# The token mixing between attention and the channel network: blocks turned by transposes, token sums taken with U stationary over 512 columns

**Trace summary.** One profiled execution on the slowest core, in us unless ns is written; L12 is line 12 of the kernel. 1 busy time (PEld: TensorE's weight loads), 2 busy tenths in 40 slices (PEclk: granted clock), 3 DMA queues, 4 the chain that ended last, 5 costly groups with the idle time before them and its releaser, 6 DMA issues.

```text
span 656.6 us, 12957 instructions
## 1 busy us (share of the span) xinstructions
PE 650.6 (99%) x4221; PEld 610.9 (93%) x4221; DVE 466.8 (71%) x820; ACT 418.7 (64%) x885; POOL 285.8 (44%) x339
## 2 busy tenths in 40 slices
PE   8999999999999999999999999999999999999997
PEld 8899999999999999999999999999999999999996
DVE  6899999999999996964444666444443478867655
ACT  7788888888888887754444454355443347556554
POOL 3556666555566433265555555777754100000000
PEclk9899999999999999999999999999999999999999
DMA  5665545455653331012222222212221212222422
GB/s 131 163 178 134 135 126 125 122 139 151 143 148 102 91 103 49 17 49 66 74 76 78 77 64 66 65 65 65 64 65 49 81 38 63 64 64 64 130 65 96
DMA packets 36382, 59.85 MB, mean 91 GB/s; under 512 B 7984, under 2 KB 14608, under 8 KB 36336
## 3 DMA queue, kind: packets, MB, share of 16 engines
q1 hardware_dynamic: 36112, 59.03, 32.9%
q10 hardware_dynamic: 224, 0.23, 0.1%
HBM read 36.72 MB, written 4.62 MB: 63 GB/s over the span
## 4 chain that ended last, share of the span: by engine, by line
PE 97%; DVE 2%; issue 0%; ACT 0%; DVEq 0%
PE psum L1753 20%; PE psum L1723 17%; PE psum L1685 11%; PE psum L1645 10%; PE psum L1611 10%; PE psum L1779 10%; PE psum L1623 10%; PE psum L1586 3%; PE psum L1803 2%; PE psum L1656 2%; PE psum L1566 1%; PE psum L1827 0%; DVE neg_max L1192 0%; PE psum L1598 0%; DVE probs_T_lo L1203 0%
## 5 line engine op out<-in xcount | busy, mean ns | idle before, releaser
L1203 DVE TENSOR_TENSOR probs_T_lo<-psum,probs_T_hi 128x384 fp32r<-128x384 f32 x192 | 97.6, 550 | 4.1 <-ACT probs_T_hi L798 4.0
L1192 DVE TENSOR_REDUCE neg_max<-psum 128x1 f32<-128x768 f32 x96 | 91.4, 953 | 9.6 <-PE psum L1611 6.4
L788 ACT ACTIVATE probs<-psum,neg_max 128x768 f32<-128x768 f32 x96 | 87.6, 913 | 4.3 <-DVE neg_max L1192 3.6
L1623 PE MATMUL psum<-identity,probs 128*128 128x128 f32 x576 | 79.9, 275 | 0.9 <-DVE probs_T_lo L1203 0.9
L1645 PE MATMUL psum<-probs_T_hi,v_parts 128*128 128x256 f32 x288 | 79.3, 305 | 0.0
L710 POOL TENSOR_TENSOR k_B<-rawB,q_B 128x512 fp32r<-128x512 f32 x32 | 41.6, 1301 | 71.0 <-ACT q_B L868 71.0
L1645 PE MATMUL psum<-probs_T_lo,v_parts 128*128 128x256 f32 x288 | 72.3, 280 | 0.0
L1611 PE MATMUL psum<-k_A,q_A 128*128 128x512 f32 x192 | 70.5, 370 | 0.5 <-ACT probs L788 0.5
L1623 PEld LDWEIGHTS psum<-identity,probs 128*128 128x128 f32 x576 | 65.9, 141 | 2.1 <-issue 1.6
L1611 PE MATMUL psum<-k_B,q_B 80*128 80x512 f32 x192 | 61.2, 342 | 0.0
L798 ACT CAST probs_T_hi<-psum 128x384 fp32r<-128x384 f32 x96 | 46.1, 480 | 23.0 <-PE psum L1623 21.9
(11 more groups left out here) (240 smaller groups left out, 1868.9 us busy)
## 6 DMA issues: line engine op xcount, KB each, us to landing
rawB<-in_moe_w_ch SPq DMA_DIRECT2D x32, 256.0 KB, 2.6
k_A<-qk_hi SPq DMA_DIRECT2D x30, 192.0 KB, 4.2
rawA<-in_moe_w_ch SPq DMA_DIRECT2D x16, 256.0 KB, 3.3
qk_raw<-in_moe_w_ch SPq DMA_DIRECT2D x16, 256.0 KB, 3.0
rawA<-in_moe_w_in SPq DMA_DIRECT2D x16, 256.0 KB, 2.7
rawB<-in_moe_w_out SPq DMA_DIRECT2D x16, 256.0 KB, 3.0
qk_raw<-in_q SPq DMA_DIRECT2D x16, 192.0 KB, 3.3
v_raw<-in_v SPq DMA_DIRECT2D x16, 192.0 KB, 2.4
```

The costliest lines, as they stand in the source:

```text
L788: nc.scalar.activation(probs[s][:], psum[:, s * 2 * BANK:s * 2 * BANK + S], ACT.Exp, bias=neg_max[:, i % 4:i % 4 + 1], scale=1.0, accum_ou ...
L1192: nc.vector.tensor_reduce(neg_max[:, i % 4:i % 4 + 1], psum[:, s:s + S], AX.X, ALU.max, negate=True).then_inc(maxed, 1)
L1203: nc.vector.tensor_tensor(lo[:, t0:t1, cols], bank(b, (t1 - t0) * P).rearrange("p (t n) -> p t n", n=P), hi[:, t0:t1, cols].bitcast(F32), ...
L1623: last = nc.tensor.transpose(psum[:, at:at + P], probs[i % 2][:, t * P:(t + 1) * P], identity[:])
```

**Timings so far.**

| | before |
|---|---|
| median of 3 runs | 657.21 us |
| the profiled execution | 658.42 us, span 656.6 us |
| TensorE busy | 650.6 us (99%) |
| VectorE busy | 466.8 us (71%) |
| ScalarE busy | 418.7 us (64%) |
| GpSimd busy | 285.8 us (44%) |
| chain that ended last | TensorE 97%, VectorE 2% |
| granted TensorE clock | 0.997 |

**Computes.**

```python
# attention (clustered, 2 batches x 8 heads, 768 tokens, 64 wide) gives x: [2, 768, 512]
xt = x.transpose(0, 2, 1)
h = xt @ U @ V                      # U: [768, 32], V: [32, 768]
u = x + h.transpose(0, 2, 1)
ch = np.maximum(u @ w_ch1, 0.0) @ w_ch2
x2 = u + ch
# second network, on x2
h2 = np.maximum(x2 @ w_in, 0.0)     # then a conv over 3 tokens, a sigmoid gate, and @ w_out
```

**Modification.** TensorE now turns the tiles in transposing mode against the plain identity. The token sums are taken apart from this, once per batch (`sum_low`): U's high and low parts (64 columns) are stationary, and the high and low parts of `x`, 512 channels wide, move through: 12 products a batch. GpSimd makes these parts head by head (`split_x`). ScalarE takes out one half of the sums (`rest_low`), VectorE adds the other (`add_low`), ScalarE writes two copies of the high part (`high_low`) and VectorE the low part (`low_low`). The eight `turn_low` and the small VectorE sums are gone, and the order of the blocks is new.

```diff
+            def split_x(g, par, b):          # GpSimd, after each head's three normalize
+                pool.tensor_copy(x_hi[b][:, :, cols], x[:, b, :, cols]).then_inc(x_split_hi, 1)
+                pool.wait_ge(x_split_hi, h + 1)
+                pool.tensor_tensor(x_lo[b][:, :, cols], x[:, b, :, cols], x_hi[b][:, :, cols].bitcast(F32),
+                                   ALU.subtract).then_inc(x_split, 1)
...
+            def rest_low(b):                 # ScalarE
+                act.wait_ge(low_summed, b + 1)
+                nc.scalar.copy(low_rest, psum[R:2 * R, 7 * BANK:7 * BANK + DM]).then_inc(low_rest_out, 1)
+            def high_low(b):                 # ScalarE
+                act.wait_ge(low_added, b + 1)
+                for part in (0, 2):
+                    nc.scalar.copy(low_T[b][part * R:(part + 1) * R, :], low_sum).then_inc(low_high, 1)
+            def add_low(b):                  # VectorE
+                dve.wait_ge(low_rest_out, b + 1)
+                nc.vector.tensor_tensor(low_sum, psum[0:R, 7 * BANK:7 * BANK + DM], low_rest, ALU.add
+                                        ).then_inc(low_added, 1)
+            def low_low(b):                  # VectorE
+                dve.wait_ge(low_high, 2 * b + 2)
+                nc.vector.tensor_tensor(low_T[b][R:2 * R, :], low_sum, low_T[b][0:R, :].bitcast(F32), ALU.subtract
+                                        ).then_inc(low_split, 1)
...
                     if j in (6, 8):          # VectorE, last head
                         add_parts(h, par, (j - 4) // 2)
-                    if last and j == 5:
-                        sum_low(0)
...
+                    if last and j == 8:
+                        add_low(0)
+                        low_low(0)
...
                 for t in range(NT):          # TensorE, mix_cross
-                    last = nc.tensor.matmul(mix_slot(i)[:, t // 3, t % 3, :], x[:, b, t, j * P:(j + 1) * P],
-                                            U_turn[:, t, :], start=(t % 3 == 0), stop=True, skip_group_check=True)
+                    last = nc.tensor.matmul(mix_slot(i)[:, t // 3, t % 3, :], x[:, b, t, j * P:(j + 1) * P], identity[:],
+                                            start=(t % 3 == 0), stop=True, is_transpose=True, skip_group_check=True)
...
+            def sum_low(b):                  # TensorE
+                pe.wait_ge(x_split, H * (b + 1))
+                for t in range(NT):
+                    for i, part in enumerate((x_hi, x_lo)):
+                        last = nc.tensor.matmul(psum[0:2 * R, 7 * BANK:7 * BANK + DM], U_parts[:, t, :], part[b][:, t, :],
+                                                start=(t == 0 and i == 0), stop=(t == NT - 1 and i == 1))
+                last.then_inc(low_summed, 1)
...
             def mix_back(i):
-                pe.wait_ge(low_taken, i + 1)
+                pe.wait_ge(low_split, b + 1)
...
                         weigh(h, par, 2, 1)  # TensorE, last head, j == 7
                         if last:
-                            turn_low(0)
+                            sum_low(0)
                     if j == 8:
                         if last:
                             mix_cross(2)
-                            turn_low(1)
                         turn_back(h, par, 2)
...
-            for i in range(NX - 1):
-                mix_back(i)
-                if i and i + 2 < NX:
-                    mix_cross(i + 2, banks=(0,))
-                if i:
-                    turn_low(i + 1)
-                if i and i + 2 < NX:
-                    mix_cross(i + 2, banks=(1,))
-                if i + 1 == UP_AT:
-                    up(0, 0, 0)
+            mix_back(0)
+            mix_back(1)
+            mix_cross(3)
+            mix_back(2)
+            mix_cross(4)
+            mix_back(3)
+            sum_low(1)
+            mix_cross(5)
+            mix_cross(6)
+            up(0, 0, 0)                      # waits for low_act of blocks 0 to 3
+            mix_back(4)
+            mix_back(5)
+            mix_back(6)
+            mix_cross(7)
             up(1, 1, 0, between=lambda: mix_back(NX - 1))
```

More of the change, by code:

```diff
@@ L129, in build @@
         UP_AT = NX - 2
-        U_turn = sb("U_turn", [P, NT, P + R])
+        U_raw = sb("U_raw", [P, NT, R])
+        U_parts = sb("U_parts", [P, NT, 2 * R], F32R)
         V_raw = sb("V_raw", [R3, S])
         V_parts = sb("V_parts", [R3, S], F32R)
-        low_sum = sb("low_sum", [P, R])
-        low_parts = sb("low_parts", [P, 3, R])
-        low_T = [sb(f"low_T{i}", [R3, P], F32R) for i in range(2)]
+        low_T = [m[0:R3, 0:DM] for m in qk_hi]
         act_hi = sb("act_hi", [P, B, KT, S], F32R)
         act_lo = sb("act_lo", [P, B, KT, S], F32R)
+        x_hi, x_lo = ([m[:, b, :, :].rearrange("p c n -> p (c n)").rearrange("p (t n) -> p t n", t=NT) for b in range(B)]
+                      for m in (act_hi, act_lo))
         x_flat = x[:].rearrange("p b t n -> p (b t n)")
@@ L198, in build @@
         gated = qk_scaled
+        low_rest, low_sum = qk_scaled[0:R, 0:DM], conv_all[0:R, 0:DM]
         kept = [gate[:, 0:HALF], gate[:, HALF:S], conv_all[:, 0:HALF]]
@@ L254, in build @@
         pair_done = sem("pair_done")
-        U_laid = sem("U_laid")
+        U_high = sem("U_high")
+        U_split = sem("U_split")
+        x_split_hi = sem("x_split_hi")
+        x_split = sem("x_split")
         V_high = sem("V_high")
@@ L259, in build @@
         low_summed = sem("low_summed")
+        low_rest_out = sem("low_rest_out")
+        low_added = sem("low_added")
         low_high = sem("low_high")
         low_split = sem("low_split")
-        low_turned = sem("low_turned")
-        low_taken = sem("low_taken")
         mix_up = sem("mix_up")
@@ L317, in mix_slot @@
             at = (i % 3) * 2 * BANK
-            return psum[:, at:at + 2 * BANK].rearrange("p (a n) -> p a n", a=2)[:, :, 0:3 * (P + R)].rearrange(
+            return psum[:, at:at + 2 * BANK].rearrange("p (a n) -> p a n", a=2)[:, :, 0:3 * P].rearrange(
                 "p a (t n) -> p a t n", t=3)
-        def low_at(i):
-            return 7 * BANK + i % 2 * P if i <= UP_AT else (i - 2) % 3 * 2 * BANK
         def first_rows(i):
@@ L475, in _ @@
                 load_v(2 + par, par)
-            sp.dma_start(U_turn[:, :, P:P + R], U.rearrange("(t p) r -> p t r", p=P)).then_inc(mix_loaded, 16)
+            sp.dma_start(U_raw[:], U.rearrange("(t p) r -> p t r", p=P)).then_inc(mix_loaded, 16)
             for i in range(3):
@@ L613, in normalize @@
                                    ALU.mult).then_inc(pair_done, 1)
+            def split_x(g, par, b):
+                h = 2 * g + par
+                cols = bass.ds((h - b * H) * D, D)
+                pool.wait_ge(pair_done, NT // 2 * (h + 1))
+                pool.sem_inc(passed_pool, 1)
+                pool.tensor_copy(x_hi[b][:, :, cols], x[:, b, :, cols]).then_inc(x_split_hi, 1)
+                pool.wait_ge(x_split_hi, h + 1)
+                pool.sem_inc(passed_pool, 1)
+                pool.tensor_tensor(x_lo[b][:, :, cols], x[:, b, :, cols], x_hi[b][:, :, cols].bitcast(F32),
+                                   ALU.subtract).then_inc(x_split, 1)
             def split_v(g, par):
@@ L634, in pair_of_heads @@
                 normalize(g - 1, 0, b, 2)
+                split_x(g - 1, 0, b)
                 choose(2 * g + 1)
@@ L642, in pair_of_heads @@
                 normalize(g - 1, 1, b, 2)
+                split_x(g - 1, 1, b)
             pool.wait_ge(scale_set, 2)
@@ L733, in _ @@
                 normalize(NH // 2 - 1, 0, B - 1, m)
+            split_x(NH // 2 - 1, 0, B - 1)
             for i in range(len(FIRST_BLOCKS)):
@@ L741, in _ @@
                 normalize(NH // 2 - 1, 1, B - 1, m)
+            split_x(NH // 2 - 1, 1, B - 1)
             low_B(1)
@@ L825, in period @@
                         nc.scalar.copy(V_parts[:], V_raw[:]).then_inc(V_high, 1)
+                        nc.scalar.copy(U_parts[:, :, 0:R], U_raw[:]).then_inc(U_high, 1)
                         for k in range(2):
@@ L832, in period @@
                         take_weighted(h, par, 2)
+                    if last and j == 8:
+                        rest_low(0)
+                        high_low(0)
                     if last and j == 6:
@@ L878, in high_T, with take_block, high_act @@
                 nc.scalar.copy(T_block(0, i, j), X_block(b, i, j)).then_inc(T_hi_done, 1)
[L880 to L886, removed]
+            def rest_low(b):
+                act.wait_ge(low_summed, b + 1)
+                if b:
+                    act.wait_ge(low_added, b)
+                nc.scalar.copy(low_rest, psum[R:2 * R, 7 * BANK:7 * BANK + DM]).then_inc(low_rest_out, 1)
[3 more added lines that the diff above has]
+                    nc.scalar.copy(low_T[b][part * R:(part + 1) * R, :], low_sum).then_inc(low_high, 1)
+            def take_block(i):
+                b, c = i // KT, i % KT
+                if i == 0:
```

(144 more changed lines are left out.)

**Forecast.** TensorE, busy 99% of the span, was taken to bound the kernel: 657.2 - 3.5 us of work + 5.3 us of waits = 659.0, with perhaps half a microsecond from engines ending later: 659.5 us, range 656.2 to 661.8.

**Effect.** The kernel now needs 0.91% more time.

After the change the median is 663.62 us (663.24 to 665.17, four runs), beside 657.09 us (656.79 to 658.32, four runs) before. The ratio is 1.0091, with a 95% interval of 1.0073 to 1.0109: the kernel became about 6 us slower.

What follows compares the result with a forecast made beforehand.

Steps and rivals of the forecast that it cites:

- new waits: TensorE in the mixing: waits for the product with V, a slot and block 3's low part, together 5.3 us.
- the work saved: TensorE in the mixing: blocks and small turns removed, 24 products added; its work falls by about 3.5 us.
- the slow clock after the long wait: TensorE after its wait before the first product with V: the forecast had no term for a slower clock.
- a wait in attention's last head: TensorE in attention's last head: the forecast had no wait there and said attention stays as it is.
- the long wait: TensorE before the first product with V, behind the sum's chain through VectorE and ScalarE: about 3.4 us.
- The wait for the fourth block's low part: First product of the channel network waits for block 3's low part, behind ScalarE's taking out of the second sum: about 1.3 us.
- The wait for a PSUM slot: In the mixing, the next block's turn waits for its slot: about 0.6 us.
- one crossing: TensorE in the mixing: crossing a block, the removed work, costs 1.63 us, applied to eight blocks.
- the turning of a block: TensorE in the mixing: turning six tiles costs 0.58 us; eight blocks save 8 x 1.05 = 8.4 us.
- the small turns: TensorE in the mixing: the eight small turns of the parts go, saving about 0.9 us.
- the sums: TensorE in the mixing: 24 added products over 512 columns, 0.24 us apart, cost 5.8 us.
- GpSimd in attention: Attention loop: two new GpSimd passes a head, about 1.6 us, fit in its idle 1.73 us; attention stays.

**Why the prediction was wrong.**

Forecast were 659.5 us and a loss of 2.3 us; measured were 663.6 us and a loss of 6.5 us by the medians. The direction and the mechanism named, new waits that outweigh the work saved, were right, and the time lay above the range (656.2 to 661.8 us). Three terms of the sum failed: the slow clock after the long wait and a wait in attention's last head, both put at nothing, and the work saved, put 1 us too high.

**The main cause.** The change takes the token sums of a whole batch in one piece and so late in attention that only 0.9 us of TensorE's work is left to cover the chain from the sum to the first product with V. TensorE stood for 3.60 us where it had not stood before, and after that, in the profiled execution, the granted clock was 0.50 (1.2 GHz) from 260 to 266 us, which cost 2.3 us more. With the same products on TensorE and the first sum taken four microseconds earlier (and U's parts made earlier), the clock stayed at 1.00 and 0.75 us were left of the long wait: the stretch of the mixing took 29.0 us against 35.3 us after the change and 28.75 us before it, and the kernel 659.0 us, 0.2% above the kernel before (ratio 1.0018).

**The long wait: right.** It was put at 3.4 us and measured at 3.60 us. The chain was as described: attention's last parts on VectorE, the addition (0.67 us), two copies on ScalarE (1.26 us together), the subtraction (1.01 us, estimated at 0.65 us). The subtraction takes 0.68 us where GpSimd is idle, so GpSimd's pass beside it, itself part of the change, is the likely reason for 0.3 us of the chain (rows in the last section).

**The clock: a step that is missing.** The sum treated TensorE's idle time as costing its own length and nothing more. Filled with 50 small products, the wait stayed but the clock stayed at 1.00, and the work behind it took 6.27 us in place of 8.56 us: 2.3 us. The slow products hid 0.53 us of another wait, so the gross loss was 2.8 us. This is the loss of the profiled execution, not of each. Its fall of the clock alone takes 0.005 off the whole-span mean (3.4 us' worth of full clock in 663.4 us), and two of the four executions had 0.997, so they cannot have had it in this length; where they lost clock no trace shows. By time, the filled wait brought 1.7 us (ratio 1.0065 against 1.0091). Even so the kernel was 0.65% slower than before, 4.3 us and not the 2.3 us forecast, so the clock alone does not explain the miss.

The Trainium skill, "TensorE: Matmul & The Clock Gate", Part 1, says that the default state of TensorE's clock is throttled and that activity releases it, with two levels, 1.2 and 2.4 GHz. This trace agrees on the levels: 0.50 and 1.00 are the only levels that the windows inside a steady stretch show.

**The wait in the last head: missing.** The forecast counted the two blocks that are turned between attention's last products as 2.1 us of pure saving. Those blocks also covered the turned tile's way through ScalarE and VectorE. With shorter blocks TensorE waited 1.11 us for the low parts of the last tile of attention weights. VectorE's new pass over U's parts was only a quarter of it: without that pass 0.86 us of wait remained. With the first sum placed in front of these products the wait was gone.

**The wait for the fourth block's low part: right.** It was put at 1.3 us and measured at 1.13 us; it stayed in every kernel that was run. The wait for a PSUM slot was put at 0.6 us; it was 0.52 to 0.53 us wherever the clock was full, and hidden where it was slow. A wait of 0.31 us for block 4 was not named.

**The work saved: too large.** It was put at 3.5 us. The stretch lasted 28.75 us before without a wait; with the first sum placed early it lasted 29.0 us with 2.7 us of waits, so 26.3 us of work: 2.5 us saved. The forecast took one crossing (1.63 us) for all eight, while five of them took about 1.53 us, for example 0.82 and 0.70 us for the two halves of one (before):

```profile
258.45 0.98 PE L1803 MATMUL psum<-U_turn,x 128*128 128x160 f32 x6
259.27 0.27 PE L1818 MATMUL psum<-identity,low_parts 128*96 128x128 f32 x1
259.38 0.98 PE L1803 MATMUL psum<-U_turn,x 128*128 128x160 f32 x6
260.08 0.63 PE L1827 MATMUL psum<-V_parts,low_T 96*128 96x384 f32 x2
```

It took the turning of a block from the turning of attention's weights (0.58 us), while a block took 0.65 us at full clock. These two make 1.1 us over eight blocks; the small turns (0.8 us, not 0.9) and the sums (5.6 us, not 5.8) nearly cancel.

**The sum as it came out.** New waits 6.15 us (3.60 + 1.13 + 1.11 + 0.31), slow products 2.8 us, work saved 2.4 us: 6.15 + 2.8 - 2.4 = 6.6 us, which is what the stretch grew by in the profiled execution. The forecast had 5.3 us of waits, nothing for slow products and 3.5 us saved.

**GpSimd in attention: right, but for 0.25 us.** Its two passes a head took 0.51 and 1.01 us and filled what had been an idle time of 1.73 us: 0.29 us of it was left in the steady loop. Attention did not stay quite as it was: on TensorE eleven heads of the loop took 160.94 us before and 161.20 us after, and 161.16 to 161.20 us in the four other kernels that were run, which keep these passes. That is 0.25 us, and most of the 0.3 us by which the mixing starts later. What causes it is not isolated.

**What to carry to other kernels.**

Joining many small sums into one long product saves time on TensorE, but it also gathers their dependences into one: ask what TensorE has left to do when the joined product ends, and compare that with the whole chain through the other engines. Shortening a block that stands between a product and its consumer makes that consumer wait, so the saving of such a block counts only down to the chain it covers. And where a wait of a few microseconds appears on a TensorE that was never idle, price the slow clock after it as well, and look at the granted clock of every execution before you take that price for all of them; filling the wait with dummy products shows it in one run.

**What the runs showed of the hardware.**

The profiled execution after stood idle on TensorE for 3.60 us, after a steady stretch at full clock, and was at 0.50 from 260 to 266 us. With VectorE adding the sum's halves ahead of attention's last parts it stood for 2.74 us and was at 0.50 from 260 to 266 us as well; but one of the four executions of that kernel had 1.000 over its whole span. With U's parts made early the four products right behind a wait of 3.60 us still ran at full clock (0.93 us), and the clock fell only then (0.62 from 260 to 262 us, 0.50 from 262 to 266 us). In the mixing, idle times of 1.1 us left it at 1.00 in every kernel. The early fall in the kernel before (0.57 from 16 to 20 us) had no idle time of TensorE above 1.0 us ahead of it. Why it comes in some executions and not in others is open. The 96-row products with V took 1.62 us for four at 0.50 and 0.93 us at 1.00 (profile durations, with their fixed part), the six transposes of a block 1.16 and 0.61 us from start to start.

In the rows below VectorE and GpSimd take longer where their passes overlap; each of these subtractions reads two operands in SBUF. The subtraction over 32 x 512 took 1.01 us in the kernel after, where it starts inside GpSimd's pass (258.65 to 259.64 us) and ends 0.54 us behind it. With the first sum placed early, GpSimd is idle at that time and the same subtraction took 0.68 us (first line). Where VectorE adds the halves first, its subtraction also starts first (last two lines): it took 0.75 us, and GpSimd's pass, which starts inside it, 1.23 us where it took 0.99 us in the kernel after.

```profile
254.86 0.68 DVE L1261 TENSOR_TENSOR qk_hi<-conv_all,qk_hi 32x512 fp32r<-32x512 f32 x1 [1.39 <-ACT qk_hi L918]
258.65 0.99 POOL L625 TENSOR_TENSOR act_lo<-x,act_hi 128x384 fp32r<-128x384 f32 x1 [0.18 <-POOL act_hi L622]
259.69 0.75 DVE L1255 TENSOR_TENSOR qk_hi<-conv_all,qk_hi 32x512 fp32r<-32x512 f32 x1 [1.06 <-ACT qk_hi L912]
260.08 1.23 POOL L625 TENSOR_TENSOR act_lo<-x,act_hi 128x384 fp32r<-128x384 f32 x1 [0.18 <-POOL act_hi L622]
```
